# Units of two and three chunks for the first MLP, an earlier first unit, and a carried state in two buffers

## The chip, the cores and the metric

The kernel runs on one core of a Trainium2 chip. The metric is the device time of one execution in microseconds (us); the figure that counts is the median of several runs. Besides the plain runs there is one profiled execution, whose trace all rows below are taken from.

## The reference

Three stages follow each other. A gated linear attention with complex decays runs over 4 sequences of 768 steps, 8 heads of 48; its output becomes the rows of a 3072 x 384 matrix. Two MLPs then work on these rows, all in float32.

```python
# attention, per batch and head, t = 0..767; a = (a_re, a_im) capped in magnitude at 0.999
S_re, S_im = ar * S_re - ai * S_im + k[t] v[t]^T, ar * S_im + ai * S_re
y[t] = q[t] . S_re
x = y as (3072, 384)
# MLP1: w_in (384, 2048), w_out (2048, 384)
x = maximum(x @ w_in, 0) ** 2 @ w_out
# MLP2: w_gate and w_val (384, 1536), w_out (1536, 384)
x = (silu(x @ w_gate) * (x @ w_val)) @ w_out
```

## The kernel before

**Attention** is cut into 24 chunks of 128 steps, six to a sequence. For chunk n+1 the gates become log decays (lnrho) and phases (theta) on ScalarE (ACT) and VectorE (DVE); TensorE (PE) sums them along the chunk (`gate_sums`, `block_sums`, `phase_sums`); DVE wraps the phase (thw), ACT takes its sines (trig), DVE turns q and k (Qn, Kn, En) and PE transposes them. For chunk n, PE makes scores in four block sizes, ACT and DVE copy them into the matrix AT, and `outputs(n)` (L1435, L1438 on PE) multiplies AT with v and the queries with the carried state St. `state(n)` on PE (L1449) makes the new part of the state, DVE decays St (`decay_state`, L1038) and adds the new part (`state`, L1126 or L1129). The second half of `transposes_K(n+1)` (L1367) writes the PSUM bank from which DVE reads the new part, so it waits for that addition. ACT moves the chunk's output out (`evac_y`, yT, L714), and SyncE (SP) stores it to a scratch tensor in DRAM (L417).

**MLP1** works on units of three chunks (384 rows). A unit is 32 works: 16 `up` (nine matmuls with 384 moving columns into a bank, then relu L736 and square L739 on ACT, and a split of the result into a high and a low part on GpSimd, POOL, L545 and L547) and 16 `down` (nine matmuls that add the result into three banks). Each product is made of three float32r matmuls, of high and low parts. A unit's x is loaded by SP from the scratch tensor (xin, L423) and split by ACT (xhi, L730) and DVE (xlo, L1138).

**The order of the works.** PE, ACT and the others each run in order. A chunk of attention has eleven slots, and a list deals the works of MLP1 to them, one to a slot:

```python
STREAM = [None] * (CPU * SLOTS + 5) + of_unit(0, [WORKS[0], None, WORKS[1], None])
for u in range(NU - 1):
    STREAM += of_unit(u, WORKS[2:HEAD]) + [None] + border(u)
STREAM += of_unit(NU - 1, WORKS[2:])
AFTER = [w for w in STREAM[NC * SLOTS:] if w]
```

CPU is 3 (chunks to a unit), SLOTS 11, NC 24. So the first work stands in slot 5 of chunk 4; 217 works stand inside the attention, and 39 (AFTER) behind it. The first three chunks run another order of the same steps (`early_chunk`), without works. The weights of MLP1 come in seven pieces, three of w_in and four of w_out; a piece of w_out (768 KB) is loaded into stage_out (L436), copied by ACT (wout_hi, L720) and split by DVE (wout_lo, L1049) in chunks 3, 4, 5 and 6.

**MLP2** follows MLP1, on six units of 512 rows. Its tiles lie over those of the attention, and SP loads its x and its weights (L489, L510) behind the store of MLP1's last unit but one.

Of the kernel before, what the change touches and what calls it, by code (L numbers as in the profile page):

```python
# [86 lines left out]
def build(nc, gates, qk, v, H, w_in, w_out, w_gate, w_val, w_out2, mats, masks, out):  # L87
# [22 lines left out]
    assert H == 8 and D == 48 and UPB == 2 and DM % P == 0 and F1 % P == 0 and F2 % P == 0  # L110
# [6 lines left out]
    with top:  # L117
# [94 lines left out]
        St = A("St", [KR, H, D])  # L212
# [12 lines left out]
        GR = 4  # L225
        ghi, glo = (sbuf(x_scope, n, [P, GR, UT], F32R) for n in ("ghi1", "glo1"))

# [40 lines left out]
        PLAIN, EARLY = 4, CPU  # L268
# [61 lines left out]
        LAG, SLOTS, TAIL = 2, 11, 7  # L330
# [6 lines left out]

        h_bank = lambda u, j: 3 if u == NU - 1 and j % 2 else 4


        def of_unit(u, ws):
            return [w and (*w, u) for w in ws]
# [6 lines left out]

        STREAM = [None] * (CPU * SLOTS + 5) + of_unit(0, [WORKS[0], None, WORKS[1], None])  # L350
        for u in range(NU - 1):
            STREAM += of_unit(u, WORKS[2:HEAD]) + [None] + border(u)
        STREAM += of_unit(NU - 1, WORKS[2:])
        AFTER = [w for w in STREAM[NC * SLOTS:] if w]

        def works_of(n, slots):

            return [w for w in (STREAM[(n - 1) * SLOTS + i] for i in slots) if w]
# [30 lines left out]
        def _(sp):  # L389
# [30 lines left out]
            def mlp1_load(u):  # L420
                sp.wait_ge(mlp1["xlo"], u)
                sp.wait_ge(s_xst, 32 * CPU * (u + 1))
                sp.dma_start(xin[:, :, :], xin_view[:, :, bass.ds(u * UT, UT)]).then_inc(mlp1["xin"], 16)  # L423

            def mlp1_store(u):
                sp.wait_ge(mlp1["acc"], KT3 * (u + 1))
                sp.dma_start(y1_view[:, :, bass.ds(u * UT, UT)], y1s[:, :, :]).then_inc(mlp1["yst"], 16)
# [24 lines left out]
            def unit(u, b_next, half, has_tail=True, has_head=True, has_next=True):  # L452

                for ci in range(CPU):
                    c = u * CPU + ci
                    n = c + 1
                    ahead = half * CPU + ci + 2
                    if has_head and ci == 0:
                        mlp1_load(b_next * 2 - 3 + half)
                    if has_next or ci == 0:  # L460
                        b = b_next if ahead >= 2 * CPU else b_next - 1
                        load_gates(b, ahead % (2 * CPU), n + 2)
                    if has_tail and ci == 0:
                        mlp1_store(u - 2)
                    if has_next or ci == 0:
                        load_qk(b, ahead % (2 * CPU), n + 2)
                    if has_next or ci < CPU - 2:
                        carry_phase(n + 1)
                    store(c, n)
                    if has_next or ci == 0:  # L470
                        load_v(b, ahead % (2 * CPU), n + 2)
                    if KT3 <= n + 1 < len(PIECES1):
                        weight1(n + 1)

            unit(0, 1, 0, False, False)
            sp.wait_ge(s_wlo, KT3)
            unit(1, 1, 1, False)
            for b in range(1, B - 1):
                unit(b * 2, b + 1, 0)
                unit(b * 2 + 1, b + 1, 1)  # L480
            unit(NU - 2, B, 0)
            unit(NU - 1, B, 1, has_next=False)
# [20 lines left out]
            sp.wait_ge(ev["pS"], passed(NU * CPU))  # L503
            sp.wait_ge(ev["sadd"], passed(NU * CPU))
            sp.wait_ge(s_xst, 32 * NU * CPU)
            sp.wait_ge(mlp1["yst"], 16 * (-(-UT2 // UT)))
# [21 lines left out]
        def _(pool):  # L528
# [27 lines left out]
        def _(act):  # L556
# [170 lines left out]
            def split_x(u):  # L727
                act.wait_ge(mlp1["xin"], 16 * (u + 1))
                act.wait_ge(mlp1["h"], NF1 * u)
                act.activation(xhi[:, :, :], xin[:, :, :], ACT.Copy).then_inc(mlp1["xhi"], 1)  # L730

            def relu2(base, j, bank):

                act.wait_ge(mlp1["h"], base + j + 1)
                act.wait_ge(mlp1["lo"], floor0(base + j - 1))
                act.activation(rg[:, j % 2, :], banks[bank][:, 0:UT], ACT.Relu).then_inc(mlp1["act"], 1)  # L736

                act.wait_ge(mlp1["act"], base + j + 1)
                act.activation(rg[:, j % 2, :], rg[:, j % 2, :], ACT.Square).then_inc(mlp1["g"], 1)  # L739
# [26 lines left out]
            def chunk(n):  # L766
# [12 lines left out]
                if n > CPU and n % CPU == 1:  # L779
                    split_x(n // CPU - 1)  # L780
# [864 lines left out]
```

## Time and profile before

| | |
|---|---|
| median of 3 runs | 1200.56 us (1200.02 to 1200.76) |
| the profiled execution: its time, its span | 1200.15 us, 1198.4 us |
| PE busy with matmuls | 1124.7 us, 94% of the span |
| weight loads on PE (PEld) | 1028.8 us, 86% |
| DVE, ACT, POOL busy | 678.1, 651.0, 243.7 us |
| chain that ended last, by engine | PE 75%, DVE 10%, ACT 6%, issue 5%, DMA 2% |
| DMA | 52 GB/s in the mean |

The span runs from the first to the last instruction; 1.75 us of the execution lie around it. Busy shares are means over stages with different limits, so the stages are read one by one: the first four chunks (to about 124 us), the chunks with works beside them (to 682 us), the rest of MLP1 (to 745 us) and MLP2 (to the end).

### The profile page before, as it was taken

To read this page: it belongs to the slowest core of one execution; us is meant where nothing else is said; L and a number is where in the kernel's file an instruction comes from. 1 tells how busy PE (TensorE), PEld (TensorE's weight loads), DVE (VectorE), ACT (ScalarE), POOL (GpSimd) and SP (SyncE) were. 2 spreads that over 40 slices of the span, in tenths; PEclk is the share of its full clock that TensorE was granted. 3 is DMA by queue.
4 is the path that set the end of the run, shared out by engine and by line. 5 is a ranking of instruction groups with operands and counts; after the bars stand their busy time and mean duration, and the time that the engine had idled before them with its cause. 6 is when DMAs were issued, how large, how long until landed. Compare 5 with 4: busy or idle time off the path is not lost.

```text
span 1198.4 us, 23774 instructions
## 1 busy us (share of the span) xinstructions
PE 1124.7 (94%) x9576; PEld 1028.8 (86%) x9576; DVE 678.1 (57%) x992; ACT 651.0 (54%) x1250; POOL 243.7 (20%) x269
## 2 busy tenths in 40 slices
PE   3657999999999999999999999999999999999998
PEld 2546988989999989999989999898888888888887
DVE  6986878888887888887887311342222222222212
ACT  6776778778788778788786345422212222122211
POOL 2001333332333333343334344000000000000000
PEclk9877999999999999999999999999999999999999
DMA  3323222122122122122120132400000000000000
GB/s 128 109 67 100 68 67 68 54 50 84 42 71 63 42 61 60 41 60 61 55 70 28 32 125 73 132 27 27 27 1 27 27 27 27 1 27 1 28 1 27
DMA packets 42092, 62.49 MB, mean 52 GB/s; under 512 B 3840, under 2 KB 35456, under 8 KB 41600
## 3 DMA queue, kind: packets, MB, share of 16 engines
q1 hardware_dynamic: 41984, 60.97, 16.5%
q8 instruction: 77, 1.26, 0.4%
q14 instruction: 31, 0.25, 0.1%
HBM read 46.77 MB, written 14.16 MB: 51 GB/s over the span
## 4 chain that ended last, share of the span: by engine, by line
PE 75%; DVE 10%; ACT 6%; issue 5%; DMA 2%; SPq 0%; DVEq 0%; ACTq 0%
PE bank L1557 8%; PE bank L1558 8%; PE bank L1556 8%; PE bank L1461 4%; PE bank L1463 4%; PE bank L1580 4%; PE bank L1462 4%; PE bank L1576 4%; PE bank L1578 4%; PE bank L1477 4%; PE bank L1481 4%; PE bank L1479 4%; PE bank L1385 2%; PE bank L1367 2%; PE bank L1435 1%
## 5 line engine op out<-in xcount | busy, mean ns | idle before, releaser
L1262 DVE TENSOR_TENSOR prod<-bank,silu 128x512 f32<-128x512 f32 x72 | 49.8, 691 | 291.5 <-PE bank L1558 282.3
L886 ACT ACTIVATE silu<-bank 128x512 f32<-128x512 f32 x60 | 35.9, 598 | 269.6 <-PE bank L1558 269.6
L545 POOL CAST ghi<-rg 128x384 fp32r<-128x384 f32 x128 | 83.4, 652 | 459.3 <-ACT rg L739 459.3
L547 POOL TENSOR_TENSOR glo<-rg,ghi 128x384 fp32r<-128x384 f32 x128 | 151.2, 1181 | 10.2
L1461 PE MATMUL bank<-xhi,win_hi 128*128 128x384 f32 x384 | 132.4, 345 | 5.4 <-ACT rg L736 2.9
L1477 PE MATMUL bank<-ghi,wout_hi 128*128 128x384 f32 x384 | 130.5, 340 | 0.0
L1463 PE MATMUL bank<-xhi,win_lo 128*128 128x384 f32 x384 | 129.5, 337 | 0.0
L1462 PE MATMUL bank<-xlo,win_hi 128*128 128x384 f32 x384 | 129.2, 336 | 0.0
L1481 PE MATMUL bank<-ghi,wout_lo 128*128 128x384 f32 x384 | 128.9, 336 | 0.0
L1479 PE MATMUL bank<-glo,wout_hi 128*128 128x384 f32 x384 | 128.9, 336 | 0.0
L736 ACT ACTIVATE rg<-bank 128x384 f32<-128x384 f32 x128 | 62.3, 487 | 86.9 <-PE bank L1463 86.4
L1580 PE MATMUL bank<-wo_hi,p_lo 128*128 128x384 f32 x288 | 97.1, 337 | 0.0
L1576 PE MATMUL bank<-wo_hi,p_hi 128*128 128x384 f32 x288 | 97.0, 337 | 0.0
L1578 PE MATMUL bank<-wo_lo,p_hi 128*128 128x384 f32 x288 | 96.7, 336 | 0.0
L1461 PEld LDWEIGHTS bank<-xhi,win_hi 128*128 128x128 f32 x384 | 72.6, 189 | 7.7 <-issue 3.7
L891 ACT ACTIVATE p_hi<-prod 128x512 fp32r<-128x512 f32 x72 | 45.1, 626 | 59.5 <-DVE prod L1262 41.4
L1477 PEld LDWEIGHTS bank<-ghi,wout_hi 128*128 128x128 f32 x384 | 72.5, 189 | 0.8
L1462 PEld LDWEIGHTS bank<-xlo,win_hi 128*128 128x128 f32 x384 | 72.7, 189 | 0.0
L1463 PEld LDWEIGHTS bank<-xhi,win_lo 128*128 128x128 f32 x384 | 72.7, 189 | 0.0
L1479 PEld LDWEIGHTS bank<-glo,wout_hi 128*128 128x128 f32 x384 | 72.5, 189 | 0.0
L1481 PEld LDWEIGHTS bank<-ghi,wout_lo 128*128 128x128 f32 x384 | 72.4, 188 | 0.0
L739 ACT ACTIVATE rg<-rg 128x384 f32<-128x384 f32 x128 | 67.4, 526 | 4.1
(158 smaller groups left out, 2669.4 us busy)
## 6 DMA issues: line engine op xcount, KB each, us to landing
gates_sb<-in_gates SPq DMA_DIRECT2D x48, 192.0 KB, 2.5
qk_sb<-in_qk SPq DMA_DIRECT2D x24, 384.0 KB, 3.1
v_sb<-in_v SPq DMA_DIRECT2D x24, 192.0 KB, 2.5
xT_scratch<-yT SPq DMA_DIRECT2D x48, 96.0 KB, 2.1
xin<-xT_scratch SPq DMA_DIRECT2D x8, 576.0 KB, 4.1
y1T_scratch<-y1s SPq DMA_DIRECT2D x8, 576.0 KB, 3.4
x<-y1T_scratch SPq DMA_DIRECT2D x6, 768.0 KB, 4.4
out<-o_sb SPq DMA_DIRECT2D x5, 768.0 KB, 4.1
```

The costliest lines, as they stand in the source:

```text
L547: pool.tensor_tensor(glo[:, j % GR, :], rg[:, j % 2, :], ghi[:, j % GR, :].bitcast(F32), ALU.subtract)\
L1461: nc.tensor.matmul(h, win_hi[:, k, c], xhi[:, k, :], start=k == 0, stop=False)
L1462: nc.tensor.matmul(h, win_hi[:, k, c], xlo[:, k, :], start=False, stop=False)
L1463: ins = nc.tensor.matmul(h, win_lo[:, k, c], xhi[:, k, :], start=False, stop=k == KT3 - 1)
L1477: nc.tensor.matmul(dst, wout_hi[:, j, c], ghi[:, j % GR, :], start=j == 0, stop=False, skip_group_check=True)
L1479: nc.tensor.matmul(dst, wout_hi[:, j, c], glo[:, j % GR, :], start=False, stop=False, skip_group_check=True)
L1481: ins = nc.tensor.matmul(dst, wout_lo[:, j, c], ghi[:, j % GR, :], start=False, stop=j == NF1 - 1, skip_group_check=True)
L1556: nc.tensor.matmul(dst, hi[:, k, c], xh[:, k, :], start=k == 0, stop=False)
L1557: nc.tensor.matmul(dst, hi[:, k, c], xl[:, k, :], start=False, stop=False)
L1576: nc.tensor.matmul(dst, p_hi[:, j % GR, t], wo_hi[:, j, :], start=j == 0, stop=False, skip_group_check=True)
L1578: nc.tensor.matmul(dst, p_hi[:, j % GR, t], wo_lo[:, j, :], start=False, stop=False, skip_group_check=True)
L1580: nc.tensor.matmul(dst, p_lo[:, j % GR, t], wo_hi[:, j, :], start=False, stop=j == NF2 - 1, skip_group_check=True).then_inc(mlp2["out"], 1)
```

## The change

MLP1 gets nine units, of 2, 3, 3, 3, 3, 3, 3, 2 and 2 chunks, so that three of them work on 256 rows and their matmuls have 256 moving columns. The list has no empty places any more; a table (PACE) says how many works each slot of a chunk takes. Chunk 3, the last of the early ones, has four works in slots 4 and 5, between `phase_sums` and `outputs`, and the split of the first unit's x; chunk 4 has ten, and from chunk 5 on there are eleven, or ten where n % 3 is 2. 228 works stand inside the attention (36 of 256 columns, 192 of 384), and 60 behind it, all of 256 columns. The matmuls of MLP1 are 1953 inside and 351 behind before the change, and 324 + 1728 inside and 540 behind with it. The pieces of w_out are loaded and split one chunk earlier (chunks 2 to 5). The state St has two buffers, so that the decay of the state reads one and writes the other and waits for the outputs of the chunk before instead of its own; and on DVE `denominator(n + 2)` moves from ahead of the decay to behind `rotate_end`.

```diff
-    CPU = 3
-    UT = CPU * CH
-    NU = TOK // UT
     NC = TOK // CH
+    UNITS = (2, 3, 3, 3, 3, 3, 3, 2, 2)
+    NU = len(UNITS)
+    LAST = [sum(UNITS[:u + 1]) for u in range(NU)]
...
-        St = A("St", [KR, H, D])
+        St = A("St", [KR, 2, H, D])
...
-        STREAM = [None] * (CPU * SLOTS + 5) + of_unit(0, [WORKS[0], None, WORKS[1], None])
+        STREAM = of_unit(0, WORKS[0:2])
...
+        PACE = {1: (0,) * 11, 2: (0,) * 11, 3: (0, 0, 0, 0, 2, 2, 0, 0, 0, 0, 0), 4: (1,) * 10 + (0,), 5: (1,) * 11}
+        SLOT, dealt = {}, 0
+        for n in range(1, NC + 1):
+            for i, count in enumerate(PACE.get(n, (1,) * 10 + (0 if n % 3 == 2 else 1,))):
+                SLOT[n, i] = STREAM[dealt:dealt + count]
+                dealt += count
+        AFTER = STREAM[dealt:]
...
+            def chunk(n):
+
+                if n - 1 == LAST[0]:
+                    sp.wait_ge(s_wlo, KT3)
+                    mlp1_load(0)
+                if next_unit(n):
+                    mlp1_load(next_unit(n))
+                if n + 2 <= NC:
+                    load_gates((n + 1) // CPB, (n + 1) % CPB, n + 2)
...
+                store(n - 1, n)
+                if n + 2 <= NC:
+                    load_v((n + 1) // CPB, (n + 1) % CPB, n + 2)
+                if KT3 <= n + 2 < len(PIECES1):
+                    weight1(n + 2)
...
                 squares(n + 2)
+                if n == EARLY:
+                    split_x(0)
                 copy64(n)
-                if n == KT3:
-                    weight1(n)
+                if KT3 <= n + 1:
+                    weight1(n + 1)
+                works(n, 4)
                 sines(n + 1)
+                works(n, 5)
                 copy32(n)
...
-                dve.wait_ge(ev["pY"], n)
-                dve.tensor_tensor(St[:, :, :], St[:, :, :], bc(DT[:, NG - 1, :, 0:1], [KR, H, D]), ALU.mult)\
+                dve.wait_ge(ev["pY"], n - 1)
+                dve.wait_ge(ev["sadd"], passed(n - 1))
+                dve.tensor_tensor(St[:, n % 2, :, :], St[:, (n - 1) % 2, :, :],
+                                  bc(DT[:, NG - 1, :, 0:1], [KR, H, D]), ALU.mult)\
...
                     capped(n + 2)
-                    denominator(n + 2)
                 decay_state(n)
                 state(n)
                 if nxt:
                     rotate_end(n + 1)
+                if n + 2 <= NC:
+                    denominator(n + 2)
                 if n + 2 <= NC:
                     log_gates(n + 2)
...
                 phases(n + 1)
+                if n == EARLY:
+                    split_x(0)
                 to_start(n)
...
                 phase_sums(n + 1)
+                works(n, 4, 5)
                 outputs(n)
```

The first place is ACT in chunk 3. The rows begin with the second of the squares of chunk 5's gates (t<-gates_sb) and end with the copies into AT, on which `outputs(3)` waits; before:

```order
L562 ACTIVATE t<-gates_sb 128x384
L709 ACTIVATE AT<-bank 64x4x64 x2
L720 ACTIVATE wout_hi<-stage_out 128x1536
L645 ACTIVATE t<-thw 128x384
L650 ACTIVATE trig<-thw 128x8x48
L654 ACTIVATE trig<-t,minus_half_pi 128x8x48
L693 ACTIVATE AT<-bank 32x8x32 x2
L702 ACTIVATE AT<-bank 16x8x16 x4
```

and with the change:

```order
L575 ACTIVATE t<-gates_sb 128x384
L743 ACTIVATE xhi<-xin 128x3x256
L722 ACTIVATE AT<-bank 64x4x64 x2
L733 ACTIVATE wout_hi<-stage_out 128x1536
L750 ACTIVATE rg<-bank 128x256
L753 ACTIVATE rg<-rg 128x256
L750 ACTIVATE rg<-bank 128x256
L753 ACTIVATE rg<-rg 128x256
L658 ACTIVATE t<-thw 128x384
L663 ACTIVATE trig<-thw 128x8x48
L667 ACTIVATE trig<-t,minus_half_pi 128x8x48
L750 ACTIVATE rg<-bank 128x256
```

The split of x and two relu-square pairs now stand ahead of the sines, and a third pair between the sines and the copies into AT (L706, L715).

The second place is DVE in chunk 3, from the phase of chunk 4 (theta) to its wrapped phase (thw); before:

```order
L986 SCALAR_TENSOR_TENSOR theta<-t,phase_base 128x384
L1116 TENSOR_TENSOR QN<-QN,DT 96x8x64 x2
L1093 COPY_PREDICATED AT<-masks_sb,bank 64x8x64 x2
L1098 COPY_PREDICATED AT<-masks_sb,bank 64x8x4x8 x2
L992 TENSOR_SCALAR t<-bank 128x384
L995 SCALAR_TENSOR_TENSOR thw<-t,bank 128x384
```

and with the change:

```order
L1005 SCALAR_TENSOR_TENSOR theta<-t,phase_base 128x384
L1159 TENSOR_TENSOR xlo<-xin,xhi 128x3x256
L1137 TENSOR_TENSOR QN<-QN,DT 96x8x64 x2
L1114 COPY_PREDICATED AT<-masks_sb,bank 64x8x64 x2
L1119 COPY_PREDICATED AT<-masks_sb,bank 64x8x4x8 x2
L1011 TENSOR_SCALAR t<-bank 128x384
L1014 SCALAR_TENSOR_TENSOR thw<-t,bank 128x384
```

The split (xlo), which needs ACT's xhi, stands ahead of four steps of the attention.

The third place is DVE at the end of a chunk from chunk 4 on, from the turned queries to the log gates; t<-t is `denominator`. Before:

```order
L1010 TENSOR_TENSOR Qn<-fF,trig 128x768
L1013 TENSOR_TENSOR Kn<-fG,trig 128x768
L948 TENSOR_SCALAR lnrho<-t 128x384
L953 TENSOR_TENSOR t<-t 128x384
L1038 TENSOR_TENSOR St<-St,DT 96x384
L1129 TENSOR_TENSOR St<-bank,St 96x384
L1030 TENSOR_TENSOR En<-fE,trig 128x768
L959 TENSOR_TENSOR lnrho<-lnrho,t 128x384
```

and with the change:

```order
L1029 TENSOR_TENSOR Qn<-fF,trig 128x768
L1032 TENSOR_TENSOR Kn<-fG,trig 128x768
L967 TENSOR_SCALAR lnrho<-t 128x384
L1058 TENSOR_TENSOR St<-St,DT 96x384
L1150 TENSOR_TENSOR St<-bank,St 96x384
L1049 TENSOR_TENSOR En<-fE,trig 128x768
L972 TENSOR_TENSOR t<-t 128x384
L978 TENSOR_TENSOR lnrho<-lnrho,t 128x384
```

The two steps on St moved one place forward, past `denominator`.

## Rows read from the trace of the kernel before

**Rows 1.** The page: the span, and the granted clock in 40 slices

```profile
span 1198.4 us, 23774 instructions
PEclk9877999999999999999999999999999999999999
```

**Rows 2.** Who waited for whom on PE: us, times, longest us

```profile
PE bank L1435 <- ACT AT L702: 20.8, 3, 7.6
...
PE bank L1367 <- DVE St L1129: 8.3, 8, 1.9
...
PE bank L1367 <- ACT yT L714: 4.0, 5, 1.1
...
PE bank L1367 <- DVE St L1126: 1.9, 3, 0.6
```

**Rows 3.** Windows: length, busy PE, PEld, DVE, ACT, POOL, PEclk, DMA, GB/s

```profile
100.00:110.00 10.00, 9.34 (x121) 8.73 (x122) 4.58 (x7) 3.75 (x5) 0.00 (x0) 0.53 0.44 149
700.00:750.00 50.00, 50.00 (x284) 49.18 (x283) 7.45 (x4) 23.69 (x39) 21.20 (x28) 1.00 0.34 119
```

**Rows 4.** Timeline of ACT (start, us): outputs of chunks 2 to 6 moved out

```profile
69.36 0.60 ACT L714 ACTIVATE yT<-bank 112x512 f32<-112x512 f32 x1
...
91.83 0.60 ACT L714 ACTIVATE yT<-bank 112x512 f32<-112x512 f32 x1
...
123.59 0.60 ACT L714 ACTIVATE yT<-bank 112x512 f32<-112x512 f32 x1 [0.17 <-PE bank L1438]
...
153.36 0.58 ACT L714 ACTIVATE yT<-bank 112x512 f32<-112x512 f32 x1
...
183.18 0.58 ACT L714 ACTIVATE yT<-bank 112x512 f32<-112x512 f32 x1
```

**Rows 5.** Timeline, chunk 3: SP, ACT, DVE and PE

```profile
76.16 1.77 SPq L395 DMA_DIRECT2D gates_sb<-in_gates  x2
...
81.77 0.52 ACT L560 ACTIVATE t<-gates_sb 128x384 f32<-128x384 f32 x1 [3.53 <-DMA gates_sb<-in_gates]
...
84.65 0.51 ACT L645 ACTIVATE t<-thw 128x384 f32<-128x384 f32 x1
...
79.48 1.28 DVE L1116 TENSOR_TENSOR QN<-QN,DT 96x512 f32<-96x512 f32 x2
...
83.68 0.55 DVE L995 SCALAR_TENSOR_TENSOR thw<-t,bank 128x384 f32<-128x384 f32 x1
...
88.10 0.67 PE L1435 MATMUL bank<-AT,v_sb 128*48 128x128 f32 x4 [7.57 <-ACT AT L702]
```

**Rows 6.** Timeline, chunk 4: SP's load of x, and ACT's split of it

```profile
98.71 0.38 SPq L423 DMA_DIRECT2D xin<-xT_scratch  x1
...
105.10 1.16 ACT L730 ACTIVATE xhi<-xin 128x1152 fp32r<-128x1152 f32 x1 [5.01 <-DMA xin<-xT_scratch]
```

**Rows 7.** Timeline: relu of two works behind the attention, and chunk 3's scores16

```profile
709.44 0.49 ACT L736 ACTIVATE rg<-bank 128x384 f32<-128x384 f32 x1 [2.07 <-PE bank L1463]
...
712.56 0.49 ACT L736 ACTIVATE rg<-bank 128x384 f32<-128x384 f32 x1 [0.69 <-PE bank L1463]
...
76.26 1.07 PE L1394 MATMUL bank<-Q,K 96*64 96x32 f32 x32
```

**Rows 8.** Timeline, end of chunk 9: DVE and PE

```profile
266.30 1.31 DVE L953 TENSOR_TENSOR t<-t 128x384 f32<-128x384 f32 x1 [0.55 <-ACT t L584]
...
268.18 0.56 DVE L1129 TENSOR_TENSOR St<-bank,St 96x384 f32<-96x384 f32 x1
...
268.79 0.64 PE L1367 MATMUL bank<-ident,Kn 128*96 128x128 f32 x4 [1.29 <-DVE St L1129]
```

**Rows 9.** Timeline behind the attention: last unit's first matmul, unit 6 moved out, MLP2's first weight

```profile
691.97 0.45 PE L1461 MATMUL bank<-xhi,win_hi 128*128 128x384 f32 x1 [1.93 <-DVE xlo L1138]
...
697.91 1.23 ACT L748 ACTIVATE y1s<-bank 128x384 f32<-128x384 f32 x3
...
710.39 1.48 ACT L725 ACTIVATE wg_hi<-stage 128x1536 fp32r<-128x1536 f32 x1
```

More of the change, by code:

```diff
@@ L338, in build @@
         h_bank = lambda u, j: 3 if u == NU - 1 and j % 2 else 4
+        slot_of = lambda u, j: (u * NF1 + j) % GR1
         def of_unit(u, ws):
-            return [w and (*w, u) for w in ws]
+            return [(*w, u) for w in ws]
         def border(u):
@@ L450, in _ @@
             weight1(2)
[L452 to L482, printed above, removed]
+            def chunk(n):
[6 more added lines that the diff above has]
+                    load_gates((n + 1) // CPB, (n + 1) % CPB, n + 2)
+                if next_unit(n - 1):
+                    mlp1_store(next_unit(n - 1) - 1)
+                if n + 2 <= NC:
+                    load_qk((n + 1) // CPB, (n + 1) % CPB, n + 2)
+                if n + 2 <= NC:
+                    carry_phase(n + 1)
+                store(n - 1, n)
+                if n + 2 <= NC:
+                    load_v((n + 1) // CPB, (n + 1) % CPB, n + 2)
+                if KT3 <= n + 2 < len(PIECES1):
+                    weight1(n + 2)
+            for n in range(1, NC + 1):
+                chunk(n)
+            mlp1_store(NU - 3)
             mlp1_load(NU - 1)
@@ L500, in store2_last @@
                     sp.dma_start(out_view[:, u * CP2 + tb, :], o_sb[:, tb, :]).then_inc(mlp2["ost"], 16)
[L503 to L506, printed above, removed]
+            sp.wait_ge(ev["pS"], passed(NC))
+            sp.wait_ge(ev["sadd"], passed(NC))
+            sp.wait_ge(s_xst, 32 * NC)
+            sp.wait_ge(mlp1["yst"], 16 * (1 + next(u for u in range(NU) if LAST[u] >= CP2)))
             load2(0)
@@ L1137, in split_x @@
                 dve.wait_ge(mlp1["xhi"], u + 1)
-                dve.tensor_tensor(xlo[:, :, :], xin[:, :, :], xhi[:, :, :].bitcast(F32), ALU.subtract)\
+                dve.tensor_tensor(xlo[:, :, 0:tokens(u)], xin[:, :, 0:tokens(u)], xhi[:, :, 0:tokens(u)].bitcast(F32),
+                                  ALU.subtract)\
                     .then_inc(mlp1["xlo"], 1)
@@ L1437, in outputs @@
                     if not first(n):
-                        ins = nc.tensor.matmul(dst, St[:, h, :], q_chunk[:, h, :, :], start=False, stop=True)
+                        ins = nc.tensor.matmul(dst, St[:, (n - 1) % 2, h, :], q_chunk[:, h, :, :], start=False, stop=True)
                 ins.then_inc(ev["pY"], 1)
@@ L1453, in up @@
             def up(u, j):
-                base = u * NF1
+                i, t = u * NF1 + j, tokens(u)
                 pe.wait_ge(mlp1["xlo"], u + 1)
-                pe.wait_ge(mlp1["act"], base + j - (1 if u == NU - 1 and j else 0))
+                pe.wait_ge(mlp1["act"], i - (1 if u == NU - 1 and j else 0))
+                if u == 0 and j == 0:
+                    pe.wait_ge(ev["expG"], PLAIN)
                 c = slice(j * P, (j + 1) * P)
-                h = banks[h_bank(u, j)][:, 0:UT]
+                h = banks[h_bank(u, j)][:, 0:t]
                 for k in range(KT3):
-                    nc.tensor.matmul(h, win_hi[:, k, c], xhi[:, k, :], start=k == 0, stop=False)
-                    nc.tensor.matmul(h, win_hi[:, k, c], xlo[:, k, :], start=False, stop=False)
-                    ins = nc.tensor.matmul(h, win_lo[:, k, c], xhi[:, k, :], start=False,
+                    nc.tensor.matmul(h, win_hi[:, k, c], xhi[:, k, 0:t], start=k == 0, stop=False)
+                    nc.tensor.matmul(h, win_hi[:, k, c], xlo[:, k, 0:t], start=False, stop=False)
+                    ins = nc.tensor.matmul(h, win_lo[:, k, c], xhi[:, k, 0:t], start=False,
                                            stop=k == KT3 - 1)
@@ L1467, in down @@
             def down(u, j):
-                base = u * NF1
-                pe.wait_ge(mlp1["lo"], base + j + 1)
+                i, g, t = u * NF1 + j, slot_of(u, j), tokens(u)
+                pe.wait_ge(mlp1["lo"], i + 1)
+                if u == 0 and j == 0:
+                    pe.wait_ge(ev["expE"], PLAIN)
+                    pe.wait_ge(ev["expD"], PLAIN)
+                    pe.wait_ge(ev["thw"], PLAIN)
                 if u == 0 and j % 4 == 0:
```

105 lines of the change are left out of this document (58 added, 47 removed).

## The prediction

> **What bounds the kernel now.** I read the page first: 40 slices of 30 us, and the granted clock below full only in the first four [rows 1]. Then the waits of PE: the largest, 20.8 us in three, are those of `outputs` in the first three chunks [rows 2]. Then stretches: PE is busy 9.34 of 10 us at 100 to 110 us, but at a granted clock of 0.53, and 50.00 of 50 behind the attention at full clock [rows 3]. So the kernel has two regimes. To about 124 us a chain through ACT, DVE and DMA sets the pace, PE waits and often runs at the lower of its two clocks (1.2 instead of 2.4 GHz). From then on PE sets the pace and loses little: the waits of the second half of `transposes_K` are 8.3 us behind the addition to St, 1.9 us behind its copy and 4.0 us behind ACT's yT [rows 2]. Work that is moved on PE from the second regime to the first is worth its whole length if the chain there has room; work that PE gains in the second regime costs its whole length.
>
> **The change, part by part.** I go by the starts of ACT's yT, which end the chunks: chunk 4 took 123.59 - 91.83 = 31.76 us, chunk 5 29.77 and chunk 6 29.82 [rows 4].
>
> *One matmul of 256 columns.* The relu of one `up` follows that of the last by 3.12 us, at full clock and with PE never idle [rows 7, 3]. Between them lie 18 matmuls, so one takes 173.3 ns; 384 columns at 2.4 GHz are 160, which leaves 13.3 ns. A matmul of 256 columns is then 106.7 + 13.3 = 120 ns, a work of nine 1.08 us instead of 1.56. No row shows 256 columns. The step can't be below 120 if the 13.3 stay, and can't be above 173.3, the step that holds a weight load of the same size today. In between, a new weight load of 128 columns must fit into 120 ns. The nearest row is scores16: 32 matmuls with weights of 64 columns and only 32 moving ones take 1.07 us [rows 7]; they go in turn to two halves of the array, so a load of 64 columns repeats every 2 x 1.07 / 32 = 67 ns at most, the run-out of the last matmul counted in. Twice that is 134 ns for 128 columns, again at most. I take 120, because without the run-out the load comes out shorter than that; 134 stays for the range.
>
> *Chunk 2* takes over a weight piece. In chunk 3, where the piece stood, ACT got its gates 5.6 us after their issue [rows 5]. The copy and the subtraction fall into gaps that ACT and DVE have while they wait for thw; I count +0.6 us.
>
> *Chunk 3* gets the stall. In chunk 4 the load of x was issued 6.88 us behind the start of chunk 3's yT (98.71 - 91.83), x came 6.39 us later, and ACT stood still for 5.01 us [rows 4, 6]. Chunk 2's yT starts at 69.36 [rows 4], now 0.6 later; the same 6.88 us put the load at 76.8. It is two thirds as long and again behind a weight piece, and I put its landing at 82, between 6.39 x 2/3 and 6.39 us later. The gates of chunk 5 are now behind it in the queue; they came at 81.77 before [rows 5] and I put them at 83. ACT: squares to 84.0, xhi to 84.8 (1.16 us for 1152 columns, 0.49 for 384 [rows 6, 7]: about 0.85 for 768). DVE has stood still since 80 and makes xlo to 85.8. From there to thw it needs what it needed from 79.48 to 84.23, 4.75 us [rows 5]: thw at 90.5 instead of 84.2. PE runs `up` 0 from 85.9, cold after some 5 us of rest: nine matmuls of 256 / 1.2 GHz, 1.9 us. ACT takes relu and square (0.8 us a pair, each 0.49 for 384 columns less 0.1 for the third that is gone), then `up` 1, 1.9 us, and its pair to 91.2. Then sines, the third pair and the copies into AT: 3.45 us from the sines' start to `outputs` before [rows 5], 0.8 more now, so `outputs` at 95.3 instead of 88.10. Chunk 3 ends 7.2 us later (bounds +5 with a full clock and gates at 82.3, +9.5 with x at 83 and the gates at 85).
>
> *Chunk 4* loses its stall (5.01 us) and the xhi (1.16). PE was at 0.53 of its clock there [rows 3]; after four works in chunk 3 I expect it warm for the transposes, 1.7 us less for ACT to wait. Against it stand two more pairs on ACT, +1.0, and four works in PE's queue ahead of `block_sums`, +1.0. Together -5.9 us (bounds -3 and -8).
>
> *Chunk 5* has eleven works of 1.08 instead of 1.56 us, 5.3 us less on PE; ACT and DVE take over as bounds. Four of these works stand ahead of `block_sums` (-1.9 on the chain), and the pairs are shorter (-0.6): -2.5 (0 to -4). *Chunk 6* loses its weight piece, 1.5 us of ACT: -1.5 (0 to -3.5).
>
> *Chunks 7 to 24* are bound by PE. By the end of chunk 6 PE has done 32 x 1.08 + 4 x 1.56 = 40.8 us of works against 25 x 1.56 = 39.0, so 1.8 us less are left of the 338 us inside the attention, which are equal (1953 x 173.3 ns; 324 x 120 + 1728 x 173.3).
>
> *The state.* At the end of chunk 9 `denominator` waits 0.55 us for ACT and takes 1.31; decay and addition follow it, and PE waits 1.29 us for the addition [rows 8]. With the steps on St ahead of it the addition is done 1.5 us sooner, and this wait is gone. It is the move that does this: the decay itself was started by DVE's queue, not by the outputs, so the second buffer alone gives little. All such waits are 8.3 + 1.9 = 10.2 us [rows 2]; PE then comes to its wait for yT sooner, and I count three quarters, -7.6 (bounds -2 and -10). `denominator` itself is hidden: ACT needs it only in the next chunk.
>
> *Behind the attention* 540 matmuls of 120 ns, 64.8 us, stand in place of 351 of 173.3, 60.8: +4.0 (to +11.6 with 134 ns). The wait for the last unit's x, 1.93 us [rows 9], goes, since 28 works cover the load instead of 7: -1.9. MLP2's first weight was used 11.25 us after unit 6 was moved out (710.39 - 699.14) [rows 9]; now seven works of 1.08, 7.6 us, cover its load. A weight piece and x together came within 6.39 us of x's issue [rows 6], and here store, x and weight are queued, so I count nothing; if the weight came late, ACT and then PE would lose what is missing. MLP2 is untouched.
>
> Sum: 0.6 is in the 7.2; 7.2 - 5.9 - 2.5 - 1.5 - 1.8 - 7.6 + 4.0 - 1.9 = -10.0 us, against the profiled execution's 1200.15 us, which is 0.4 below the median: **1190.5 us**.
>
> **The rivals.** (1) *The weight load sets the step.* PEld is busy 49.18 of 50 us behind the attention [rows 3]. If that is a real limit, 256 columns take 173.3 ns like 384: 540 x 53.3 ns = 28.8 us more behind the attention and some 6 us inside, where the early chunks hide part: 1225 us. It turns the change into a loss from 10.0 us / (540 + a third of 324) = 15 ns per matmul on, a step of 135. Against it speaks scores16, above, and that the 49.18 count loads of 188 ns that overlap each other (283 x 188 ns are 53 us). The Trainium skill (Perfetto Trace Analysis, Identifying the Most-Contended Engine) judges TensorE by the busy share of weight loads rather than of matmuls; by that rule this stage is at its limit and the shorter matmuls would gain nothing. The skill's page TensorE: Matmul & The Clock Gate (LDWEIGHTS) gives columns / 1.2 in ns, 107 for 128 columns; by it the step stays at 120 and the sum as it is. Chance 0.08.
>
> (2) *The stall is only moved.* x and gates land at the late bound, the works in chunk 3 run cold, and chunks 4 to 6, bound by the chain, give back 4 us in all: 9.5 - 4 - 1.8 - 7.6 + 2.1 = -1.8, 1199 us. For it speaks that DVE and ACT were busy through chunks 5 and 6. Chance 0.14.
>
> (3) *The wait for yT takes the place of the wait for St.* yT is already the last to come in five chunks [rows 2]; if it stands right behind the addition in all, 2 of the 7.6 us are left: 1196 us. Against it: at the end of chunk 9 PE had begun the first half, which waits for yT, 1.9 us ahead of the second. Chance 0.10.
>
> (4) *More than counted*: chunk 3 at its early bound and all St waits gone, below 1184. Chance 0.10.
>
> **How the numbers follow.** My forecast, 1184 to 1196, has 0.58. From 1184 to 1201 lie it, rival 3 and most of rival 2, about 0.8. A measurement of this kernel can tell some 0.2%, 2.4 us, from no change. Faster by more (below 1198.2): 0.58 + 0.10 + 0.10; of rival 2 most is within; slower is rival 1 and the late tail of rival 2, 0.12.
>
> **What would show it.** Right: `xlo` of the first unit in chunk 3 at 84 to 87 us with DVE idle some 5 us ahead of it; `outputs(3)` near 95; chunk 4 below 27 us; waits for St on PE under 3 us in sum; relus behind the attention every 2.16 us; no wait of ACT at MLP2's first weight. Wrong: relus every 2.4 us or more (rival 1); chunk 3 past 98 and chunk 4 near 30 (rival 2); the waits for yT grown by what those for St lost (rival 3).

## The result, and the profile after

The changed kernel takes 1183.01 us in the median of four runs (1181.96 to 1183.50), beside 1200.66 us (1200.02 to 1203.10) for the kernel before: a ratio of 0.9849, 95% interval [0.9835, 0.9864]. It gained 17.6 us where 10.0 were forecast, and ends 1.0 us below the forecast's range. Its profiled execution took 1182.72 us. The page of the changed kernel, as in [rows 1]:

```profile
span 1181.1 us, 24475 instructions
PEclk8878999999999999999999999999999999999999
```

Who waited for whom on PE in the changed kernel (us, times, longest us), beside [rows 2]:

```profile
PE bank L1460 <- ACT AT L715: 14.6, 3, 7.2
...
PE bank L1488 <- DVE xlo L1159: 6.4, 2, 5.5
...
PE bank L1392 <- ACT yT L727: 2.9, 5, 0.7
...
PE bank L1392 <- DVE St L1150: 1.6, 3, 0.7
```

The waits for St fell from 10.2 us to 1.6, those for yT from 4.0 to 2.9, and a wait of 5.5 us for the first unit's x is new. The timeline of ACT in the changed kernel, outputs of chunks 2 to 6 moved out, as in [rows 4]:

```profile
69.54 0.60 ACT L727 ACTIVATE yT<-bank 112x512 f32<-112x512 f32 x1
...
100.33 0.60 ACT L727 ACTIVATE yT<-bank 112x512 f32<-112x512 f32 x1
...
125.28 0.58 ACT L727 ACTIVATE yT<-bank 112x512 f32<-112x512 f32 x1
...
151.19 0.58 ACT L727 ACTIVATE yT<-bank 112x512 f32<-112x512 f32 x1
...
176.92 0.58 ACT L727 ACTIVATE yT<-bank 112x512 f32<-112x512 f32 x1
```

From such starts (the last, of chunk 24, at 682.05 us before and 661.85 after; the first SiLU of MLP2 at 747.39 and 731.87; the last matmul at 1193.12 and 1177.60) and from the spans as the pages round them comes the account by stretches, in us:

| stretch | forecast | found |
|---|---|---|
| to the end of chunk 3 | +7.2 | +8.5 |
| chunk 4 | -5.9 | -6.8 |
| chunk 5 | -2.5 | -3.9 |
| chunk 6 | -1.5 | -4.1 |
| chunks 7 to 24 | -1.8 - 7.6 = -9.4 | -13.9 |
| behind the attention, to MLP2's first SiLU | +4.0 - 1.9 = +2.1 | +4.7 |
| MLP2, to the last matmul | 0 | 0.0 |
| last matmul to the end of the span | 0 | -1.8 |
| sum | -10.0 | -17.3 |

The timeline of chunk 3 in the changed kernel (SP, ACT, DVE, PE), answering to [rows 5, 6]:

```profile
76.11 0.38 SPq L440 DMA_DIRECT2D xin<-xT_scratch  x1
...
83.18 0.52 ACT L573 ACTIVATE t<-gates_sb 128x384 f32<-128x384 f32 x1 [5.31 <-DMA gates_sb<-in_gates]
...
84.02 0.83 ACT L743 ACTIVATE xhi<-xin 128x768 fp32r<-128x768 f32 x1
84.88 0.96 DVE L1159 TENSOR_TENSOR xlo<-xin,xhi 128x768 fp32r<-128x768 f32 x1 [5.46 <-ACT xhi L743]
85.89 0.58 PE L1488 MATMUL bank<-xhi,win_hi 128*128 128x256 f32 x1 [5.51 <-DVE xlo L1159]
...
89.99 0.56 DVE L1014 SCALAR_TENSOR_TENSOR thw<-t,bank 128x384 f32<-128x384 f32 x1
...
91.79 0.51 ACT L658 ACTIVATE t<-thw 128x384 f32<-128x384 f32 x1
...
93.88 0.38 ACT L750 ACTIVATE rg<-bank 128x256 f32<-128x256 f32 x1 [0.66 <-PE bank L1490]
...
96.59 0.43 PE L1460 MATMUL bank<-AT,v_sb 128*48 128x128 f32 x4 [0.83 <-ACT AT L715]
```

ACT, DVE and PE stand still one behind the other for 5.3 to 5.5 us, as was forecast: gates at 83.18 (83), `up` at 85.89 (85.9), thw at 89.99 (90.5), `outputs` at 96.59 (95.3). Windows of the changed kernel, chunks 3 and 4 and a stretch behind the attention, as in [rows 3]:

```profile
77.00:100.00 23.00, 14.44 (x172) 12.50 (x173) 14.45 (x23) 13.36 (x29) 4.71 (x6) 0.70 0.19 62
100.00:125.00 25.00, 21.11 (x310) 19.78 (x308) 22.31 (x35) 21.24 (x44) 7.88 (x10) 1.00 0.31 97
700.00:725.00 25.00, 25.00 (x211) 25.00 (x210) 5.28 (x3) 14.08 (x27) 15.57 (x24) 1.00 0.50 182
```

Chunk 4, of which the kernel before showed a stretch at a mean granted clock of 0.53, now runs at the full one. Chunk 3 stands at 0.70 in the stretch shown; before, it was at 0.72 from 77 to 92 us. The timeline behind the attention in the changed kernel, answering to [rows 7, 9]:

```profile
691.73 0.39 PE L1488 MATMUL bank<-xhi,win_hi 128*128 128x256 f32 x1 [0.86 <-DVE xlo L1159]
...
695.26 0.38 ACT L750 ACTIVATE rg<-bank 128x256 f32<-128x256 f32 x1 [1.33 <-PE bank L1490]
...
697.42 0.38 ACT L750 ACTIVATE rg<-bank 128x256 f32<-128x256 f32 x1 [0.51 <-PE bank L1490]
...
705.38 1.49 ACT L738 ACTIVATE wg_hi<-stage 128x1536 fp32r<-128x1536 f32 x1 [0.65 <-DMA stage<-in_w_gate]
```

One relu follows the other by 2.16 us for 18 matmuls: 120 ns each. ACT waits 0.65 us for MLP2's first weight, where the forecast had no wait; PE is busy all the time there (700 to 725 us, above), so that it costs nothing. At the end of chunk 9, answering to [rows 8], PE passes from Qn to Kn in the changed kernel without a wait:

```profile
258.43 1.08 PE L1380 MATMUL bank<-ident,Qn 128*96 128x128 f32 x8
...
258.56 0.55 DVE L1150 TENSOR_TENSOR St<-bank,St 96x384 f32<-96x384 f32 x1 [1.32 <-PE bank L1474]
...
259.35 1.18 PE L1392 MATMUL bank<-ident,Kn 128*96 128x128 f32 x8
```

DVE's addition to St ended at 259.11 us, ahead of the first Kn.

### The profile page after: what moved, and what is told of

It is laid out like the page before. It is cut to its first block, busy times and chain, and to the rows that moved or that the text cites. A ratio compares the mean times of both kernels' runs of the same rounds, so it can differ in the third digit from the quotient of the medians.

```text
span 1181.1 us, 24475 instructions
## 1 busy us (share of the span) xinstructions
PE 1120.2 (95%) x9864; PEld 1027.2 (87%) x9864; DVE 672.8 (57%) x993; ACT 654.1 (55%) x1286; POOL 276.3 (23%) x301
## 3 DMA queue, kind: packets, MB, share of 16 engines
q8 instruction: 79, 1.29, 0.4%
## 4 chain that ended last, share of the span: by engine, by line
PE 82%; DVE 7%; ACT 5%; issue 4%; DMA 2%; SPq 1%; POOL 0%; DVEq 0%; POOLq 0%; ACTq 0%
PE bank L1589 8%; PE bank L1590 8%; PE bank L1588 8%; PE bank L1488 5%; PE bank L1508 5%; PE bank L1490 5%; PE bank L1489 5%; PE bank L1512 5%; PE bank L1510 5%; PE bank L1612 4%; PE bank L1608 4%; PE bank L1610 4%; PE bank L1392 2%; PE bank L1410 2%; PE bank L1380 1%
## 5 line engine op out<-in xcount | busy, mean ns | idle before, releaser
L558 POOL CAST ghi<-rg 128x384 fp32r<-128x384 f32 (+1 forms) x144 | 96.7, 671 | 408.7 <-ACT rg L753 408.4
L560 POOL TENSOR_TENSOR glo<-rg,ghi 128x384 fp32r<-128x384 f32 (+1 forms) x144 | 170.9, 1187 | 11.5
L1488 PE MATMUL bank<-xhi,win_hi 128*128 128x384 f32 (+1 forms) x432 | 141.9, 328 | 10.3 <-DVE xlo L1159 6.4
L1508 PE MATMUL bank<-ghi,wout_hi 128*128 128x384 f32 (+1 forms) x432 | 139.2, 322 | 1.1 <-POOL glo L560 0.8
L1490 PE MATMUL bank<-xhi,win_lo 128*128 128x384 f32 (+1 forms) x432 | 138.3, 320 | 0.0
L1489 PE MATMUL bank<-xlo,win_hi 128*128 128x384 f32 (+1 forms) x432 | 138.3, 320 | 0.0
L1510 PE MATMUL bank<-glo,wout_hi 128*128 128x384 f32 (+1 forms) x432 | 137.5, 318 | 0.0
L1512 PE MATMUL bank<-ghi,wout_lo 128*128 128x384 f32 (+1 forms) x432 | 137.5, 318 | 0.0
L750 ACT ACTIVATE rg<-bank 128x384 f32<-128x384 f32 (+1 forms) x144 | 64.9, 451 | 81.4 <-PE bank L1490 80.4
L753 ACT ACTIVATE rg<-rg 128x384 f32<-128x384 f32 (+1 forms) x144 | 70.5, 490 | 4.6
```

Source lines behind the costliest of these rows:

```text
L558: pool.tensor_copy(ghi[:, g, 0:t], rg[:, j % 2, 0:t]).then_inc(mlp1["hi"], 1)
L560: pool.tensor_tensor(glo[:, g, 0:t], rg[:, j % 2, 0:t], ghi[:, g, 0:t].bitcast(F32), ALU.subtract)\
L1488: nc.tensor.matmul(h, win_hi[:, k, c], xhi[:, k, 0:t], start=k == 0, stop=False)
L1489: nc.tensor.matmul(h, win_hi[:, k, c], xlo[:, k, 0:t], start=False, stop=False)
L1490: ins = nc.tensor.matmul(h, win_lo[:, k, c], xhi[:, k, 0:t], start=False, stop=k == KT3 - 1)
L1508: nc.tensor.matmul(dst, wout_hi[:, j, c], ghi[:, g, 0:t], start=j == 0, stop=False, skip_group_check=True)
```

## The experiments

Four groups of kernels ran, each group on one chip beside the kernel before (median there 1202.86, 1201.11, 1199.96 and 1200.29 us). Ratios are to the kernel before.

| kernel | median, us | ratio, 95% interval |
|---|---|---|
| e1 denominator back | 1196.56 | 0.9948 [0.9928, 0.9967] |
| e2 one buffer | 1182.89 | 0.9837 [0.9815, 0.9859] |
| e3 state edits alone | 1189.72 | 0.9891 [0.9868, 0.9915] |
| e4 units alone | 1194.99 | 0.9936 [0.9916, 0.9957] |
| e0 before, again | 1201.07 | one run |
| e5 no works in chunk 3 | 1180.62 | 0.9829 [0.9813, 0.9845] |
| e6 split later | 1181.54 | 0.9838 [0.9821, 0.9854] |
| e7 y first | 1188.07 | 0.9892 [0.9875, 0.9909] |
| e9 the change, again | 1182.68 | 0.9856 [0.9842, 0.9870] |
| e8 last border | 1180.16 | 0.9834 [0.9821, 0.9848] |
| e10 e8 with denominator back | 1191.73 | 0.9928 [0.9915, 0.9942] |
| e11 empty slot moved | 1188.65 | 0.9902 [0.9886, 0.9917] |

**e1: the change, with `denominator` ahead of the decay again.**

```diff
                     capped(n + 2)
+                    denominator(n + 2)
                 decay_state(n)
                 state(n)
...
-                if n + 2 <= NC:
-                    denominator(n + 2)
```

> The whole change, but denominator(n+2) stands ahead of the decay of the state again; the two buffers stay. Theory (the move is what shortens the wait for St): the waits of transposes_K for St come back to some 8 to 10 us in sum, and the time is 8 to 12 us above the changed kernel's 1183, so 1191 to 1195. Rival (the second buffer does it): at most 1 us above, 1183 to 1184, waits for St as in the changed kernel, 1.6 us.

It is 13.7 us slower than e2, below, which ran beside it and is as fast as the change: more than the 8 to 12 us that were expected. PE's waits for St are back with 10.7 us (10 times). Its profile also shows the granted clock at half speed in two stretches, from 237 and from 404 us; the changed kernel's has none there.

**e2: the change, with one buffer for St.**

```diff
-        St = A("St", [KR, 2, H, D])
+        St = A("St", [KR, H, D])
...
-                dve.wait_ge(ev["pY"], n - 1)
-                dve.wait_ge(ev["sadd"], passed(n - 1))
+                dve.wait_ge(ev["pY"], n)
...
```

> The whole change, but one buffer for St, so that the decay waits for the chunk's own outputs; denominator stays moved. Theory (the move does it): within 1.5 us of 1183, waits for St under 3 us. Rival (the buffer does it): 1188 or more, since the decay then starts behind outputs(n), and the addition behind it, while state(n) on PE ends only some 0.9 us later.

1182.89 us, as with two buffers, and 1.1 us of waits for St. The second buffer is worth nothing that can be measured.

**e3 and e4: the two halves apart.** e3 is the kernel before with both edits on the state; e4 is the change without them (one buffer, `denominator` ahead). Their diffs are those of e1 and e2 together, forward in e3 and back in e4.

> The kernel before with both edits on the state and nothing else: eight units of three chunks, first work in chunk 4. Theory (the state term was undersized: all of PE's waits at the second half of transposes_K go, those for yT among them): 10 to 13 us below before, 1188 to 1191. Rival (what came on top of the forecast is the new places of the units): 5 to 8 us below, 1193 to 1196.

> The units, the early start and the earlier weight pieces alone, with the state as before the change. Theory (the state term was undersized): 5 to 8 us below before, 1193 to 1196, chunk 4 at 25 us, chunk 6 near 28, and the waits for St as in before. Rival (new places of the units): 10 us or more below before, 1190 or less.

By the ratios, at 1200.66 us, the state edits alone are worth 13.1 us (± 2.8), the units with the earlier start 7.7 (± 2.5), both 18.1 (± 1.7). The halves add up to 20.8 (± 3.7), which can't be told from that. By the profiles e3 ends chunk 24 at 673.6 us instead of 682.0, though its chunk 7 runs at half clock in part (28.70 us long instead of 27.11); without that the state edits gain 10 us in the profile. e4 has chunks 5 and 6 at 26.37 and 26.74 us (before 29.77 and 29.82, with the state edits 25.91 and 25.73); for chunk 6 some 28 was expected. In its chunks 7 to 24 PE waits 8.1 us for St and 1.8 for yT; two lines of e4 there, and one of the kernel before:

```profile
PE bank L1389 <- DVE St L1148: 8.1, 8, 1.3
PE bank L1389 <- ACT yT L727: 1.8, 3, 0.7
```

```profile
PE bank L1355 <- DVE Qn L1010: 0.7, 2, 0.4
```

Both times lie where the theory had them, but its clause on yT fails: e3 keeps 4.4 us of waits for yT.

**e0: the kernel before, once more.** No edit.

> A second profile of the kernel before, to see what of its rows repeats. The granted clock: in the first profile no slice between 130 and 660 us fell below nine tenths, while the two kernels that keep TensorE's waits for the carried state (the units alone, and the change with the denominator put back) each showed two or three slices at half clock there. Theory (those waits let the clock fall in some executions): the waits of about 1 us for St stand at the same ten or so chunks, and a chunk that follows one may be some 1.6 us longer at half clock; the span is between 1196 and 1204. Rival (the falls belong to the new units, not to the waits): no slice below nine tenths between 130 and 660 us. From the last matmul to the end of the span: 5.3 us again if the kernel sets it, about 3.5 us as in the changed kernel and in all four variants if it was chance.

Two falls of the clock, and 3.4 us from the last matmul's start to the end of the span: the first profile's 5.3 was chance. The timeline of PE in e0 ahead of the second fall, and then the windows around it:

```profile
435.65 0.61 PE L1367 MATMUL bank<-ident,Kn 128*96 128x128 f32 x4 [0.66 <-ACT yT L714]
437.54 0.64 PE L1367 MATMUL bank<-ident,Kn 128*96 128x128 f32 x4 [1.28 <-DVE St L1129]
```

```profile
434.00:436.00 2.00, 1.34 (x12) 1.12 (x12) 1.46 (x3) 2.00 (x6) 1.61 (x2) 1.00 0.00 0
436.00:438.00 2.00, 0.72 (x7) 0.47 (x6) 1.90 (x4) 1.36 (x3) 0.00 (x0) 1.00 0.60 129
438.00:439.00 1.00, 1.00 (x12) 1.00 (x11) 0.82 (x2) 0.78 (x2) 0.00 (x0) 0.88 0.37 135
439.00:442.00 3.00, 3.00 (x11) 3.00 (x10) 2.36 (x4) 1.27 (x4) 0.00 (x0) 0.50 0.76 201
442.00:444.00 2.00, 2.00 (x12) 2.00 (x12) 0.34 (x1) 1.94 (x5) 1.21 (x2) 0.96 0.01 2
```

PE waits 0.66 us for yT and 1.28 for St; then, while it is busy all the time, the clock goes to 1.2 GHz for some 3 us, and the chunk takes 30.11 us. In the first profile the same two waits stand in the same chunk, nothing falls, and it takes 28.54.

**e5: the change, without works in chunk 3.** The four are dealt out in chunks 4 and 5; the split of x goes ahead of the squares on ACT and behind the rotation on DVE.

```diff
-        PACE = {1: (0,) * 11, 2: (0,) * 11, 3: (0, 0, 0, 0, 2, 2, 0, 0, 0, 0, 0), 4: (1,) * 10 + (0,), 5: (1,) * 11}
+        PACE = {1: (0,) * 11, 2: (0,) * 11, 3: (0,) * 11, 4: (1,) * 10 + (2,), 5: (1,) * 9 + (2, 2)}
```

> The changed kernel with no step of MLP1 in chunk 3: the four of chunk 3 are dealt out in chunks 4 and 5 (one slot more each with work, three slots with two), and the split of the first unit's x goes behind work that chunk 3 has in any case, on ScalarE ahead of the squares and on VectorE behind the rotation. Theory (chunk 3 pays for a TensorE that stands still for x and then works at half clock, and chunks 4 and 5 take the four steps in at about 1.5 us each because they wait anyway): chunk 3 is 6 to 8 us shorter, chunks 4 and 5 together 3 to 6 longer, yT(6) 1 to 4 us earlier than 176.9, and the time 1179 to 1182. Rival (chunks 4 and 5 are bound by TensorE, so that the steps cost there what they cost in chunk 3 or more): 1183 to 1186.

The theory holds by the profile: chunk 3 takes 24.00 us (30.79 in the change), chunks 4 and 5 together 3.8 more, chunk 6 0.8 more, and yT(6) starts at 175.1 us, 1.8 earlier. In the profiles the four works in chunk 3, with the split where it was, are a small loss (spans of 1179.4 us against 1181.1 and, once more, 1181.6): what they spare chunks 4 to 6 is less than their stall. By the ratios the two intervals overlap.

**e6: works in chunk 3, the split of x later.**

```diff
+                if n == EARLY:
+                    split_x(0)
                 squares(n + 2)
-                if n == EARLY:
-                    split_x(0)
```

That is ACT, where the split comes ahead of the squares and so no longer behind the wait for the gates (the expectation has this the wrong way round); on DVE it goes behind the neighbours of eight, ACT's sines go ahead of the works of slot 4, and the works of slot 5 behind its copies into AT.

> The changed kernel with its four steps of MLP1 kept in chunk 3, and only the split of the first unit's x moved behind the next work of ScalarE and VectorE (behind the squares' place on the one, behind the neighbours of eight on the other), with the next two works of ScalarE moved ahead of the relus. Theory (the 5.3 to 5.5 us that ScalarE, VectorE and TensorE wait for x in turn are what chunk 3 costs): outputs(3) 2 to 3 us earlier than 96.6, the time 1180 to 1181.5. Rival (the split then comes later on TensorE and the steps at half clock are the cost): outputs(3) no earlier, 1183 to 1185.

Chunk 3 is 2.8 us shorter (27.99), but `outputs(3)` started at 96.24 us, 0.35 earlier, since chunk 2 had ended 1.3 us later in this execution. PE still waits 3.7 us for x. The time lies at the upper edge of what the theory gave, and its interval reaches to the change's ratio: the chunk's length bears the theory out, the time settles nothing.

**e7: yT ahead of the magnitudes on ACT.**

```diff
                 works(n, 9)
+                works(n, 10)
+                evac_y(n)
                 if n + 2 <= NC:
                     magnitudes(n + 2)
-                works(n, 10)
-                evac_y(n)
```

The work of slot 10, which stood between the two, goes ahead of the magnitudes as well.

> The changed kernel with ScalarE's copy of yT(n) ahead of the magnitudes of chunk n + 2 instead of behind them. It tests the rival of the prediction that a wait for yT takes the place of the wait for St. Theory (TensorE still waits some 2.9 us in all for yT because ScalarE does the magnitudes first): those waits go, and the time is 1181 to 1182.5. Rival (the copy then waits on ScalarE for the outputs and the magnitudes come late for the gates): no change or longer, 1183 to 1187.

The rival holds, in another form and by more than its 1183 to 1187 us: some 5 us slower than the change by the ratios. PE's waits in e7 from 177 to 667 us:

```profile
PE bank L1392 <- ACT QN L676: 4.3, 8, 0.7
PE bank L1392 <- DVE St L1150: 2.4, 3, 0.8
```

The waits for yT are gone, but ACT's copies of the transposed q (QN) now come behind the magnitudes, and PE waits for those.

**e9, e8 and e10: the change once more; the last border; `denominator` back on it.** e10 is e8 with e1's edit. e8 is e5 with one `down` more ahead of the last unit's first `up`:

```diff
+            if u == NU - 2:
+                return old[0:6] + [new[0], old[6], new[1]]
             return old[0:5] + [new[0], old[5], new[1], old[6]]
```

> The changed kernel once more, so that the next two are read beside it on one chip, and to see what of its profile repeats. Theory (without the waits for St the granted clock does not fall in the middle of the attention): no slice below nine tenths between 130 and 640 us, runs within 2 us of each other, 1182 to 1184. Rival (the falls come by chance in any kernel): a slice at half clock here too. From the last matmul to the end of the span 3 to 4 us, so that the 5.3 us of the first profile of before were chance.

> The variant without steps of MLP1 in chunk 3 (1180.6 us), and at the border to MLP1's last unit one more `down` of the unit before stands ahead of its first `up`. It tests what is missing behind the attention, where the changed kernel lost 4.7 us against 2.1 forecast. Theory (TensorE waits 0.9 us for xlo, 0.8 for glo and 0.6 for the relu there because x has one buffer and its split starts only when the unit before has read it): the waits behind the attention fall from 2.3 to at most 1.2 us, the time is 1179 to 1180.2. Rival (the wait moves on to the relu or to glo): the sum of the waits stays above 2, 1180.6.

e9 repeats the change: every chunk from 7 to 24 within 0.03 us of the change's first profile, no fall, runs from 1182.01 to 1184.41 (2.4 us apart, where 2 were expected). e8 has the lowest median of the study, though by the ratios it can't be told from e5; on the same chip all its runs (1179.86 to 1181.25) lie below all of e9. The waits of PE behind the attention in the change, and in e8:

```profile
PE bank L1488 <- DVE xlo L1159: 0.9, 1, 0.9
PE bank L1508 <- POOL glo L560: 0.8, 1, 0.8
PE bank L1488 <- ACT rg L750: 0.6, 1, 0.6
```

```profile
PE bank L1510 <- POOL glo L562: 0.8, 1, 0.8
PE bank L1490 <- ACT rg L752: 0.6, 1, 0.6
```

The wait for xlo is gone and none took its place; the stretch to the first SiLU is 1.1 us shorter. The other two stay, 1.4 us where 1.2 was the most expected.

> The kernel with the last border, with VectorE's denominator ahead of the decay and the addition again. It tests the size of the state term, forecast at 7.6 us. Theory (TensorE's waits for St count in full, some 10.6 us, and each fall of the granted clock behind such a wait adds 1.6): chunks without a fall are 10 to 11 us longer in sum, the profile shows one to three falls, each in a chunk of about 30.1 us that begins with waits of 0.66 us for yT and 1.28 us for St, and the time is 1190 to 1195. Rival (three quarters of the waits count and the clock has nothing to do with them): 1186 to 1188.5, and falls elsewhere or none.

The theory holds but for a size: chunks without a fall were to be 10 to 11 us longer and are 9.2. A window over chunks 7 to 24, first of e8, then of e10:

```profile
175.50:660.40 484.90, 482.51 (x5555) 460.78 (x5553) 399.96 (x595) 383.00 (x779) 201.47 (x193) 1.00 0.19 56
```

```profile
175.70:673.00 497.30, 486.81 (x5555) 463.88 (x5553) 404.94 (x595) 384.25 (x779) 184.52 (x193) 0.99 0.19 54
```

And who waited in e10 in that window, first the matmuls, then the weight loads:

```profile
PE bank L1393 <- DVE St L1152: 8.1, 8, 1.3
PE bank L1393 <- ACT yT L729: 1.6, 3, 0.6
```

```profile
PEld bank L1393 <- DVE St L1152: 10.1, 8, 1.5
```

The stretch is 12.4 us longer. Two chunks of 30.11 and 30.17 us hold a fall (28.56 without one): 3.2 us. The other 9.2 are the waits: PE shows 8.1 of them, and the weight loads 10.1.

**e11: the empty slot in chunks 6, 9, 12, ...** The change leaves the last slot of every third chunk empty, as the kernel before did, but in chunks 8, 11, 14, ... and not in 6, 9, 12, ...

```diff
-                PACE.get(n, (1,) * 10 + (0 if n % 3 == 2 else 1,))
+                PACE.get(n, (1,) * 10 + (0 if n % 3 == 0 else 1,))
```

> The changed kernel with the empty slot in the chunks whose number is a multiple of three, as the kernel before had it, and no longer in those with n % 3 = 2; each piece of work stays the same, and only the works at the end of a chunk shift by one slot. It tests what of the gain in chunks 7 to 24 (13.9 us, of which some 9.3 are the waits for St and 1.9 the work moved ahead of them) comes from the place of the empty slot. Theory (in the kernel before, the empty slot lay in the chunks in which TensorE waited for yT, and the new place fills those waits): the waits for yT rise from 2.0 us towards 4, chunks 7 to 22 get 2 to 3 us longer in sum, 1184.5 to 1186. Rival (the place is neutral, and the rest is run-out that the busy time hides): chunks 7 to 22 within 0.5 us, 1182 to 1183.5.

The time is above the theory's, 5.2 to 5.7 us between the spans (1186.8 against 1181.1 and 1181.6). PE's waits in e11 from 176.9 to 667 us:

```profile
PE bank L1392 <- ACT yT L727: 6.6, 6, 1.6
PE bank L1380 <- DVE Qn L1029: 0.3, 1, 0.3
```

In the change, in this stretch:

```profile
PE bank L1392 <- ACT yT L727: 2.0, 3, 0.7
```

Chunks 7 to 22, which the expectation names, are 2.2 us longer in sum, as it said. Chunks 7 to 24, with 192 works in either kernel, are 3.4 us longer, and that is the effect of the place. e11 has seven empty slots (6 to 24) where the change has six (8 to 23), so that one work more stands behind the attention, 61 instead of 60, and that stretch is 1.1 us longer. The rest, 0.7 to 1.2 us, lies ahead of chunk 7 and is within what two executions differ by.

## Why the prediction was right in sign and short in size

**Right.** The order of the stages and the chain in chunk 3, row by row. The 120 ns: PEld is busy 25.00 of 25 us behind the attention, as it was 49.18 of 50 before, and yet the step went from 173.3 to 120 ns: 210 loads of 192 ns lie in those 25 us, 40 us in all. The Trainium skill (Perfetto Trace Analysis, Identifying the Most-Contended Engine) takes the busy share of weight loads for TensorE's headroom; by that rule nothing was to be had here. The measurement decides: loads that overlap fill the row without setting the step here. Right too was that the move of `denominator` does all of the state's part and the second buffer nothing (e1, e2; e1, with two buffers in the old order, 1196.56 us, beside e4, with one, 1194.99). Rival 1 fell with the 120 ns. Rival 2, the stall only moved, fell with chunks 4 to 6, which gave back 14.8 us. Rival 4 has the time that came, by one half of its mechanism: the St waits in full, but not an early chunk 3. That the time fell just below its 1184 us is in part luck: the units in chunks 5 and 6 (2.5 us beyond the forecast) and the dealing of the works in chunks 7 to 24 (2.9), which it does not name, gave more than the state did (3.1).

The terms missed by +1.3 us (chunk 3), -0.9 (chunk 4), -4.0 (chunks 5 and 6), -4.5 (chunks 7 to 24: -1.6 the state, -2.9 the rest), +2.6 (behind the attention) and -1.8 (the tail): -7.3 in all.

**Wrong, the step "I count three quarters, -7.6".** The waits for St, 10.2 us, count in full. e3 gives 10 us in its profile with its fall taken out, e10 against e8 9.2 us behind chunk 6 and 9.4 for the whole, each without the falls. I took a quarter off because PE would then come sooner to its wait for yT; but yT was not late there (1.6 us of waits for it in e10, 1.7 in e8, where the waits for St are gone). And I read the wait from PE alone. The weight loads, which run ahead of the matmuls, wait longer (10.1 against 8.1 in e10), and the time lost, 9.2, lies between the two.

**Missing from the sum: the clock.** A wait of 1.27 to 1.29 us for St, behind one for yT, stands in three chunks of each kernel that keeps the old order. In five profiles (before, e0, e1, e4, e10) that is 15 such waits; behind seven of them the clock fell, and each fall made its chunk 1.5 to 1.6 us longer. Two of three waits of 2.03 us for Qn at 181 to 183 us (before, e0, e3) had one too, in e0 and e3. In the eight profiles of kernels that have neither (the change, e9, e2, e5 to e8, e11) there is none between 130 and 650 us. So part of what the change gains, some 3 us in an execution with two falls, goes with them; the profiles of e1 and e4 contain it, the first profile of before does not. How often they come in unprofiled runs is not known.

**Wrong, chunks 5 and 6: -4.0 forecast, -8.0 found.** 1.5 of it belong to the state edits (e4 against the change), which I had put wholly into chunks 7 to 24. The units' part is 6.5 (e4), not 4.0. For chunk 6 I counted only the weight piece; that PE has seven works of 1.08 us in place of 1.56 there (3.4 us less) stood in my sum over the works but in no chunk. How the 3.1 us of chunk 6 divide between the two was not tried.

**Wrong, chunks 7 to 24 apart from the state: -1.8 forecast, some -4.7 found** (e4: 497.4 us, less 3.2 for two falls, against 498.9). I counted work alone and took the dealing of works to slots as neutral. It is not: in these chunks the waits for yT are 4.0 us before and 1.8 in e4, those for Qn 0.7 and none, some 2.8 us together, while those for St are 10.1 us in either on the weight loads. e11 shows that the place of the empty slot alone moves the waits for yT from 2.0 to 6.6 us. Rival 3 was about the same waits, but had them grow with the move of `denominator`; e3 shows 4.4 us of them against 4.0: 0.4 us more, not the 5.6 of the rival. The change also moves the border between units by one chunk, which e11 leaves where it is, so that e11 shows the kind of effect, but how much of these 2.9 us belongs to the slot and how much to the border is not shown.

**Mis-sized, behind the attention: +2.1 forecast, +4.7 found.** The matmuls cost what was forecast. The wait for the last unit's x did not go; it became three, 2.3 us in all: 4.0 + 2.3 - 1.9 = 4.4; the last 0.3 stay open. I asked whether x would land in time, and it did. But x has one buffer, so its split follows the last `up` of the unit before, and only two `down` stood between. e8 shows it with one more.

**Chance.** 1.8 us of the profiled gain are the tail behind the last matmul, 5.3 us in one profile of before and 3.4 in the other.

Chunk 3 was mis-sized by little (+8.5 us, bounds +5 and +9.5). The forecast's own terms give `outputs` at 91.2 + 3.45 + 0.8 = 95.45 us, not 95.3; in the trace the sines start at 91.79 instead of 91.2, and behind them ACT waits 0.66 us for the third `up`. e5's profile, shorter by 1.7 us, speaks against the early works themselves.

## What to carry to other kernels

Count a wait on the engine that sets the pace at its full length, as it came here, and read it from the matmul queue and the weight-load queue both, until a row shows the next thing to be late. When works are dealt anew, compare which chunks hold the empty slot and the unit's border with those that wait: a shift by one slot was worth 3.4 us here, a third of what the edit on the state was. For a load into a single buffer ask not only when the data lands but when the buffer's last reader lets its successor in, and what work stands between.

## What was not expected of the hardware

TensorE's clock fell to 1.2 GHz in the middle of the attention behind two waits of some 0.6 and 1.28 us with 0.6 us of transposes between them, in 7 of 15 places. It did not fall behind any of ten waits that stand alone: six of 1.28 us for St (two each in e1, e4 and e10), two of 1.60 for yT (e11) and two of 1.94 for St at 156.6 us (before and e0). Behind the single wait of 2.03 us for Qn it fell in two of three profiles. The half clock lasts some 3 us. The same program has it in one execution and not in the next. The runs of the kernel before scatter over 3.3 to 7.0 us on a chip, those of e1 and e4 over 4.0 and 3.0, those of e9 and e8 over 2.4 and 1.4. But e10, with the same waits as e1, scatters over 1.7 only, and e3, which has none of them, over 7.8, the most of all. So it isn't shown that the falls make the scatter.
